# Another order of work for the first four chunks, with weights by tiles of 64 columns and masks in three operations

### What is the reference?

```python
state = np.zeros((B, H, D, D), dtype=np.float32)
for t in range(S):
    kt, vt, rt = (k[:, :, t], v[:, :, t], r[:, :, t])
    cur = np.einsum('bhd,bhe->bhde', u[None] * kt, vt)
    y[:, :, t] = np.einsum('bhd,bhde->bhe', rt, state + cur)
    state = w[None, :, :, None] * state + np.einsum('bhd,bhe->bhde', kt, vt)
x = y.transpose(0, 2, 1, 3).reshape(B * S, H * D)
x = (x @ w_a * (x @ w_b)) @ w_out            # 384 -> 1536 -> 384
h = x @ w_in2                                # 384 -> 2048
out = (h * np.clip(h + 3.0, 0.0, 6.0) / 6.0) @ w_out2
```

### Which lines change?

Four things are changed together. On every engine the work of the first four chunks stands in another order, with other places for the splitting of the weights, and with 7 of the 20 matmuls of `keep_warm` left after the flag; the first product of chunk 1 moves behind the scale of chunk 0. The diagonal of the second half of chunk 3 is written by Pool in one operation (`late_diagonal`) in place of four on ScalarE. `mask` takes three operations instead of four, with masks laid out for it. `weights` takes tiles of 64 keys instead of 32, for all 24 chunks. Beside that, `up1` waits for the pieces of weights of its own matrix alone.

```diff
@@ -63,7 +63,7 @@
     CHUNKS = TILES * B
     EM, ER = 32, D - 32
     PARTS = 4
-    MASKS = 4
+    MASKS = 3
     WIDE = 3 * H * D + H * EM
     assert N1 == GROUPS * PB and FIRST * P == 2 * PIECE and DM <= PIECE
     assert CH == P and B * CH == TOK and S == TILES * CH and MID % FINE == 0
@@ -121,7 +121,7 @@
         with ExitStack() as att:
             rkT = sb("rkT", [P, RING, 2, NP, CH], of=att)
             nat = sb("nat", [P, RING, WIDE], of=att)
-            masks_sb = sb("masks_sb", [P, 4, P], of=att)
+            masks_sb = sb("masks_sb", [P, 2 * P + (1 + NP) * MID], of=att)
             u_all = sb("u_all", [P, H, D], of=att)
             w_u_col = sb("w_u_col", [P, 3, NP], of=att)
             own_first = sb("own_first", [P, B, H], of=att)
@@ -151,7 +151,7 @@
         s_sc = sem("rk_scaled")
         s_P, s_A = sem("weights_in_psum"), sem("weights_masked")
         s_rk, s_rku, s_kh = sem("rk_product"), sem("rku_ready"), sem("k_hat_ready")
-        s_own, s_diag = sem("own_ready"), sem("diagonal_set")
+        s_own, s_diag, s_diag_pool = sem("own_ready"), sem("diagonal_set"), sem("diagonal_set_by_pool")
         s_delta, s_dec, s_state = sem("state_increment"), sem("state_decayed"), sem("state_ready")
         s_y = sem("y_in_psum")
         s_gen = sem("general_done")
@@ -313,7 +313,9 @@
         outT_v = outT.rearrange("(c p) t -> p c t", p=P)
         st = stage[:].rearrange("p (c t) -> p c t", c=KC)
 
-        id_sb, causal_sb = [masks_sb[:, g] for g in range(2)], masks_sb[:, 2:4].bitcast(I32)
+        id_sb = [masks_sb[:, g * P:(g + 1) * P] for g in range(2)]
+        sees_early = masks_sb[:, 2 * P:2 * P + MID].bitcast(I32)
+        sees_late = masks_sb[:, 2 * P + MID:].bitcast(I32).rearrange("s (h t) -> s h t", h=NP)
         w_col, u_col = w_u_col[:, 0], w_u_col[:, 1:3].rearrange("d a b -> d (a b)")
         fine = power[:, :, 0:FINE + 1]
         coarse = power[:, :, ::FINE]
@@ -391,7 +393,7 @@
                 eng.wait_ge(s_frk[q], 16)
             for q in range(2):
                 eng.wait_ge(s_fv[q], 16)
-            eng.wait_ge(s_prod, 2)
+            eng.wait_ge(s_prod, 1)
 
         def sync_fast(sp):
             load_piece(sp, 0)
@@ -472,20 +474,31 @@
 
         def late_product(pool, q):
             pool.wait_ge(s_frk[q], 16)
-            pool.wait_ge(s_sc, 2)
+            pool.wait_ge(s_sc, q)
             pool.wait_ge(s_own_ps, q - 1)
             nc.gpsimd.tensor_tensor(out=prod[0:W2, q % 2], in0=rk_at(q)[0:W2, 0], in1=rk_at(q)[0:W2, 1],
                                     op=ALU.mult).then_inc(s_late_prod, 1)
+
+        def late_diagonal(pool):
+
+            pool.wait_ge(s_own_first, B)
+            shape = [P, 2, NP // 2, CH]
+            mine = own_first[:, B - 1].rearrange("s (g h z) -> s g h z", g=2, z=2)[:, :, :, 1:2]
+            ones = masks_sb[:, 0:2 * P].rearrange("s (g t) -> s g t", g=2)
+            nc.gpsimd.tensor_tensor(out=A_at(B - 1, 1).rearrange("s (g h) t -> s g h t", g=2),
+                                    in0=ones.unsqueeze(2).to_broadcast(shape), in1=mine.to_broadcast(shape),
+                                    op=ALU.mult).then_inc(s_diag_pool, 1)
 
         def pool_fast(pool):
             late_product(pool, 2)
             late_product(pool, 3)
             pool.wait_ge(s_sc, B)
-            for m in range(STAGES):
-                cut_low(pool, m)
+            late_diagonal(pool)
+            cut_low(pool, 0)
+            cut_low(pool, 1)
             pool.wait_ge(s_steps, 3)
             table(nc.gpsimd, tab_sT[0:W2], coarse_s[0:W2, :, ::-1], fine[0:W2, :, FINE - 1::-1]).then_inc(s_tab_sT, 1)
-            for m in range(STAGES, EARLY):
+            for m in range(2, EARLY):
                 cut_low(pool, m)
             decayed(pool, B)
             for t in range(TILES - 1):
@@ -536,13 +549,12 @@
                     for pair, part in places:
                         early, late = p, NP // 2 + pair
                         blocks = slice(late, late + 1) if first_key else slice(early, late + 1, late - early)
-                        for some in range(0, MID, EM):
-                            for half in range(2):
-                                rows = slice(HP * half, HP * half + D)
-                                out = weights_ps(q)[part + some:part + some + EM, half, blocks, :]
-                                keys = rk_at(q)[rows, 1, pair, first_key + some:first_key + some + EM]
-                                steps = rk_at(q)[rows, 0, pair, first_key:CH].rearrange("d (b t) -> d b t", t=MID)
-                                mm = pe.matmul(out, keys, steps, start=True, stop=True, skip_group_check=True)
+                        for half in range(2):
+                            rows = slice(HP * half, HP * half + D)
+                            keys = rk_at(q)[rows, 1, pair, first_key:first_key + MID]
+                            steps = rk_at(q)[rows, 0, pair, first_key:CH].rearrange("d (b t) -> d b t", t=MID)
+                            mm = pe.matmul(weights_ps(q)[part:part + MID, half, blocks, :], keys, steps,
+                                           start=True, stop=True, skip_group_check=True)
             mm.then_inc(s_P, 1)
 
         def own_of_first(pe, q):
@@ -632,10 +644,10 @@
                     pe.wait_ge(s_x_cut, B * (t + 1))
                 if n >= 1:
                     pe.wait_ge(s_act1, n)
-                if t == 0 and i in ready_up1:
-                    pe.wait_ge(s_w_cut, ready_up1[i])
             elif n >= 1:
                 pe.wait_ge(s_g, n)
+            if t == 0 and i in ready_up1:
+                pe.wait_ge(s_w_cut, ready_up1[i] - KC * (1 - m))
             cols = slice(i % PB * P, (i % PB + 1) * P)
             order = [(c, a, b) for c in range(KC) for a, b in PRODUCTS]
             if n == 0 and m == 0:
@@ -692,21 +704,19 @@
 
         def tensor_fast(pe):
             own_of_first(pe, 0)
-            keep_warm(pe, 4)
             own_of_first(pe, 1)
-            keep_warm(pe, 4)
             weights(pe, 0)
             weights(pe, 1)
+            own_of_first(pe, 2)
             outputs(pe, 0)
-            own_of_first(pe, 2)
-            outputs(pe, 1)
             weights(pe, 2)
             own_of_first(pe, 3)
+            outputs(pe, 1)
             weights(pe, 3)
             outputs(pe, 2)
-            keep_warm(pe, 8)
+            keep_warm(pe, 5)
             outputs(pe, 3)
-            keep_warm(pe, 4)
+            keep_warm(pe, 2)
             tensor_layer1(pe, True)
             tensor_layer2(pe)
@@ -767,7 +777,6 @@
                     act.wait_ge(s_own_first, q + 1)
                 else:
                     act.wait_ge(s_own, q - B + 1)
-                if q >= B:
                     act.wait_ge(s_y, q - 1)
             mine = own_first[:, q] if q < B else own[:, q % 2]
             for p in range(NP):
@@ -906,24 +915,23 @@
             def own_and_diagonal(q):
                 act.wait_ge(s_own_ps, q + 1)
                 nc.scalar.activation(own_first[:, q], own_ps(q), ACT.Copy).then_inc(s_own_first, 1)
-                for half in range(2):
+                for half in range(2 if q < B - 1 else 1):
                     diagonal(act, q, half)
 
             own_and_diagonal(0)
             own_and_diagonal(1)
-            for m in range(4):
-                cut_high(act, m)
+            cut_high(act, 0)
+            cut_high(act, 1)
             own_and_diagonal(2)
             x_high(act, 0, True)
+            own_and_diagonal(3)
             x_high(act, 1, True)
-            own_and_diagonal(3)
-            for m in range(4, STAGES):
-                cut_high(act, m)
+            cut_high(act, 2)
             x_high(act, 2, True)
-            cut_high(act, STAGES)
-            cut_high(act, STAGES + 1)
+            cut_high(act, 3)
+            cut_high(act, 4)
             x_high(act, 3, True)
-            for m in range(STAGES + 2, EARLY):
+            for m in range(5, EARLY):
                 cut_high(act, m)
             scalar_layer1(act, True)
             scalar_layer2(act)
@@ -961,21 +969,21 @@
 
         def own_weight(dve, q):
             dve.wait_ge(s_rku, q - B + 1)
-            dve.wait_ge(s_diag, 2 * (q - 1))
+            dve.wait_ge(s_diag, 2 * q - 3)
             dve.tensor_reduce(own[:, q % 2], r_nat(q), AX.X, ALU.add).then_inc(s_own, 1)
 
         def mask(dve, q):
             dve.wait_ge(s_P, q + 1)
-            dve.wait_ge(s_diag, 2 * q + 2)
-            early, late = slice(0, MID), slice(MID, CH)
+            dve.wait_ge(s_diag, 2 * q + 2 if q < B - 1 else 2 * q + 1)
+            if q >= B - 1:
+                dve.wait_ge(s_diag_pool, 1)
+            dve.copy_predicated(A_of(q)[:, :, :, MID:CH], sees_late.unsqueeze(1).to_broadcast([P, 2, NP, MID]),
+                                weights_ps(q)[:, :, NP // 2:, :]).then_inc(s_A, 1)
             for g in range(2):
-                pairs = slice(NP // 2 * g, NP // 2 * (g + 1))
```

(27 more changed lines are left out.)

### What did one profiled run look like?

How to read it: one execution, slowest core, us unless ns; L and a number is a source line. 1 busy time by engine, 2 the same in 40 slices (tenths; PEclk the granted TensorE clock), 3 DMA queues, 4 the chain that set the end, 5 groups by cost and what they waited for, 6 DMA issues and landing times.

```text
span 932.0 us, 16764 instructions
## 1 busy us (share of the span) xinstructions
PE 920.1 (99%) x7216; PEld 758.0 (81%) x7216; DVE 372.8 (40%) x638; ACT 329.6 (35%) x652; POOL 178.7 (19%) x160
## 2 busy tenths in 40 slices
PE   7999999999999999999999999999999999999997
PEld 6888888888888888888888888888888888888886
DVE  6655434434452444333332344343343343343332
ACT  4654322432333233334222243343343333333332
POOL 2877201210211111100555580000000000000000
PEclk8999999999999999999999999999999999999999
DMA  9552302221112113013211120100200100100001
GB/s 294 178 154 79 101 35 70 85 80 47 64 52 86 52 52 104 34 56 117 93 52 48 54 94 1 34 35 0 68 1 1 69 0 10 59 1 1 34 1 38
DMA packets 24050, 56.68 MB, mean 61 GB/s; under 512 B 2336, under 2 KB 8096, under 8 KB 23968
## 3 DMA queue, kind: packets, MB, share of 16 engines
q1 hardware_dynamic: 19568, 46.87, 15.6%
q10 hardware_dynamic: 4400, 8.65, 2.4%
HBM read 46.08 MB, written 9.44 MB: 60 GB/s over the span
## 4 chain that ended last, share of the span: by engine, by line
PE 97%; DVE 1%; DMA 0%; ACT 0%; issue 0%; SPq 0%; DVEq 0%
PE up_ps L646 32%; PE up_ps L724 21%; PE acc_ps L660 16%; PE acc_ps L738 11%; PE att_ps L738 11%; PE att_ps L545 2%; PE att_ps L609 1%; PE att_ps L604 1%; PE att_ps L574 1%; PE att_ps L590 1%; PE att_ps L598 1%; DMA first_rk<-in_rk_turned 0%; PE acc_ps L559 0%; PE up_ps L684 0%; PE up_ps L545 0%
## 5 line engine op out<-in xcount | busy, mean ns | idle before, releaser
L646 PE MATMUL up_ps<-x_cut,w_up 128*128 128x512 f32 x1296 | 307.4, 391 | 0.0
L646 PEld LDWEIGHTS up_ps<-x_cut,w_up 128*128 128x128 f32 x1296 | 241.8, 188 | 52.6 <-issue 3.0
L841 ACT ACTIVATE g_cut<-tmp 128x512 fp32r<-128x512 f32 x168 | 106.2, 632 | 214.5 <-DVE tmp L1055 141.9
L1063 DVE SCALAR_TENSOR_TENSOR g_cut<-tmp,g_cut 128x512 fp32r<-128x512 f32 x168 | 125.3, 746 | 117.6 <-ACT g_cut L841 117.6
L660 PE MATMUL acc_ps<-g_cut,w_down 128*128 128x512 f32 x648 | 157.3, 390 | 0.0
L660 PEld LDWEIGHTS acc_ps<-g_cut,w_down 128*128 128x128 f32 x648 | 121.3, 188 | 26.0 <-issue 0.8
L1057 DVE SCALAR_TENSOR_TENSOR tmp<-tmp,up_ps 128x512 f32<-128x512 f32 x96 | 66.1, 688 | 181.7 <-ACT tmp L835 181.7
L835 ACT ACTIVATE tmp<-up_ps,three 128x512 f32<-128x512 f32 x96 | 66.2, 690 | 171.1 <-PE up_ps L724 171.1
L1055 DVE TENSOR_TENSOR tmp<-tmp,up_ps 128x512 f32<-128x512 f32 x72 | 49.5, 688 | 172.8 <-PE up_ps L646 172.7
L724 PE MATMUL up_ps<-x_cut,w_up 128*128 128x512 f32 x432 | 105.7, 389 | 0.0
L724 PE MATMUL up_ps<-x_cut,w_in_first 128*128 128x512 f32 x432 | 105.4, 389 | 0.0
(11 more groups left out here) (110 smaller groups left out, 562.0 us busy)
## 6 DMA issues: line engine op xcount, KB each, us to landing
nat<-in_natural SPq DMA_DIRECT2D x20, 704.0 KB, 5.5
rkT<-in_rk_turned SPq DMA_DIRECT2D x20, 448.0 KB, 4.0
w_raw<-in_moe_w_out SPq DMA_DIRECT2D x28, 192.0 KB, 2.5
layer_out_T<-stage ACTq DMA_DIRECT2D x6, 768.0 KB, 3.4
x_cut<-layer_out_T SPq DMA_DIRECT2D x6, 768.0 KB, 4.3
outT<-stage ACTq DMA_DIRECT2D x5, 768.0 KB, 3.4
w_raw<-in_moe_w_in SPq DMA_DIRECT2D x12, 256.0 KB, 4.0
first_rk<-in_rk_turned SPq DMA_DIRECT2D x4, 448.0 KB, 6.7
```

Source lines behind the costliest of these rows:

```text
L646: mm = pe.matmul(up_ps[:, m, :], w_up[i // PB][:, a, m, c, cols], x_cut[:, t % 2, b, c, :], start=(z == 0), stop=(z == len(order) - 1))
L841: nc.scalar.activation(g_cut[:, n % GR, HI, :], tmp[:, n % 2, :], ACT.Copy, scale=1.0 if n < TILES * N1 else 1.0 / 6.0).then_inc(s_gh, 1)
L1063: dve.scalar_tensor_tensor(out=lo, in0=tmp[:, n % 2, :], scalar=1.0 if n < TILES * N1 else 1.0 / 6.0, in1=hi.bitcast(F32), op0=ALU.mult, o ...
```

### What were the times without the change?

| | |
|---|---|
| median of three runs | 934.0 us |
| the profiled execution | 933.77 us, span 932.0 us |
| TensorE matmul busy | 920.1 us (99% of the span) |
| TensorE weight load busy | 758.0 us (81%) |
| VectorE / ScalarE / Pool busy | 372.8 / 329.6 / 178.7 us |
| first matmul of layer 1 on the chain | 30.07 us |
| TensorE busy in 0 to 5.85, 5.85 to 13.38 us | 4.37, 5.97 us |
| TensorE busy in 13.38 to 20.59, 20.59 to 30.07 us | 4.85, 8.85 us |

### What did the forecast say?

The prediction took TensorE to bound the kernel from about 30 us on. From 934 us it took 4 us for an earlier layer 1 and 3 us for shorter weights, giving 927 us, range 922.5 to 931.0.

### Did it help?

The kernel now needs 0.57% less time.

The changed kernel takes 929.46 us, the median of five runs (927.22 to 930.67), against 934.0 us before: a ratio of 0.9943, 95% interval 0.9925 to 0.9962, so 4.5 us less. The profiled execution took 929.92 us, with a span of 928.1 us against 932.0 us. Single runs of one kernel lie up to 5 us apart in what follows, and the experiments show why: the first 30 us do not go the same way each time.

The account below looks back on a forecast made before the run.

Parts of the forecast that it names:

- an earlier start: First four chunks, ahead of layer 1: the new order lets layer 1 begin earlier, 4 us less.
- shorter weights: Weights of the 20 later chunks on TensorE: 32 matmul records instead of 64, 3 us less, possibly nothing or 6.
- bound by TensorE from 30 us on: From about 30 us on: TensorE sets the time, busy 279.72 of 280.00 us between 120 and 400 us.
- layer 1 would begin near 24 us: End of the prologue: outputs 3, one copy and one residue lead to layer 1 at about 24 us, against 30.07 us.
- 4 us of the 6 kept: Start of layer 1: two thirds of the 6 us gained count, for longer TensorE gaps and less warming work.
- the chain was reckoned over ScalarE, Pool and VectorE: Prologue: last ScalarE diagonal near 19 us, Pool's half diagonal beside it, VectorE's mask of chunk 3 ends near 21.8 us.
- that loss on the first matmuls of layer 1: Begin of layer 1: first matmuls at half clock give back 1 to 2 us of the earlier start.
- what is gained at the start stays to the end: After the prologue: only layer 1's begin, 30.07 us, and TensorE's own work can move the end; 4 us counted.
- the weights of a woven chunk would save 0.15 us: Weights of each of 20 chunks, 1.05 us on TensorE: half the excess over streaming goes, 3 us in all.
- The worse case that was named: Tiles of 64: each load stands before its matmul, 0.4 us more per chunk, cold start; 938 us, slower 0.06.

Follow-up runs that it names:

- with warming: The changed kernel with four warming matmuls put back behind the own weights of chunk 0; 929.45 us, ratio 0.993 to the kernel before.

### Why the prediction of 927 us, within 922.5 to 931.0 us, held, and where its sum did not

The time came in the range, 929.46 us, and the sign was right. The sum of 4 us from an earlier start and 3 us from shorter weights was too large: 4.5 us were measured. That the time lies so near is in part luck. The new order, put at 4 us, gave 2.5 us alone and nothing on top of the tiles; the tiles, put at 3 us, gave about 8 us alone, by the estimate below more than half of it at the start, where nothing had been expected of them.

**The main cause.** The tiles of 64 keys are what makes the kernel faster. Put alone into the kernel before, they gave 0.9915 and, on another chip, 0.9922 of its time, about 8 us; the whole change gave 0.9943 and 0.9942. The new order alone gave 0.9973, 2.5 us, and on top of the tiles nothing: side by side the tiles alone took 927.51 us and the whole change 929.42 us, 1.9 us that the runs do not quite separate.

Where the 8 us lie is an estimate from spans. From the begin of layer 1 to the end the profile before has 902.2 us, those of the tiles alone 899.0 and 898.9 us, those of the whole change 901.0 and 901.6 us. Taken from the median spans beside the experiments (934.3 and 933.5 us, 925.6 and 925.7 us, 927.6 us), layer 1 begins near 32 us before, near 27 us with the tiles alone, and near 26 us with the whole change. So about 3 of the 8 us are behind the begin of layer 1 and about 5 ahead of it. On top of the tiles the new order takes away less than 1 us of the start and adds 2.0 to 2.7 us behind it.

**That the kernel is bound by TensorE from 30 us on** was right. From the weights of chunk 4 to those of chunk 23 all profiles with tiles of 64 took the same 384.5 us, whatever the first 45 us had been. So a time saved or lost before chunk 4 is the time of the end.

**That layer 1 would begin near 24 us, with 4 us of the 6 kept,** was too large. It began 2.7 us earlier in the first profile (27.1 against 29.8 us) and 4.6 us earlier in a second. ScalarE's eight diagonals for each chunk, Pool's half diagonal (1.04 us) and the masks of chunk 3 (0.75 us for the large one, 0.90 us for the two small ones) cost about what was reckoned. But the chain was reckoned over ScalarE, Pool and VectorE, and in the changed kernel it lies on TensorE alone from 9.32 to 26.52 us: the last mask waited for the weights of chunk 3, which ended at 23.1 us, and not for the last diagonals. What was left out is TensorE at half clock: after an idle stretch of 1.53 us before 9.32 us the granted clock was 0.50 to past 21 us, the weights of a chunk took 1.56 us, and the diagonals of the last chunk ended at 21.3 us and not near 19 us. The prediction had put that loss on the first matmuls of layer 1; these ran at full clock, 2.35 us for nine, as before (2.33 us). The Trainium skill, in "TensorE: Matmul & The Clock Gate", section on the HAM clock gate, has a binary clock, 1.2 or 2.4 GHz; the stretches of 0.50 and 1.00 here agree.

**That what is gained at the start stays to the end** was the step that failed. The stretch from the begin of layer 1 to chunk 4 grew from 16.0 us to 17.8 us, and to 18.4 us where layer 1 began still earlier. The first piece of `w_down` was issued at 29.5 us before and after and could be cut at 36.0 us in both, although layer 1 began 2.7 us earlier. It stands behind 1.15 MB for chunk 5, and all of that behind Pool, which frees the buffers, and which in the new order cuts its first piece at 21.15 us, after its half diagonal, and not at 17.95 us. That the time is the same in both is chance; what holds is the place beside layer 1. The issue came 2.4 to 2.6 us after the begin of layer 1 in the four profiles of the new order with these loads, and 0.4 to 1.2 us ahead of it in the three of the old. ScalarE works in order and stood 4.13 us on it, and 27 matmuls of TensorE took 8.3 us instead of 6.3. With chunk 5's loads issued behind the pieces, and the same begin of layer 1, they took 6.59 us against 8.51, and the span was 1.5 us shorter (925.3 against 926.8 us). The median of that kernel, 928.79 us, is only 0.7 us lower, which its spread of 3.5 us hides. How much of the lateness is Pool's was not tested.

**That the weights of a woven chunk would save 0.15 us, 3 us in all,** was right in mechanism and too large: with only the tiles different, chunk 4 to 23 fell from 386.2 to 384.5 us, 0.085 us a chunk, 1.7 us. The row of weights itself became 0.15 us shorter on TensorE (0.98 to 0.83 us), as forecast, but the chunks followed each other by only 0.1 us less. A load of 32 columns took 106 ns in the mean and one of 64 columns 133 ns, so two small ones give way to one that is not much longer in itself. But the loads follow each other closely: 64 records in 0.98 us are 15 ns each, 32 records in 0.83 us are 26 ns each, so per column little is saved. The Trainium skill, same page, section "LDWEIGHTS (loading the stationary operand)", puts a load at its columns divided by 1.2, in ns; for 32 columns more that is 27 ns, and the rows give 27 ns. Only the difference agrees; the records themselves are some 80 ns longer than by that rule. The worse case that was named, four parts of the array that stand behind their loads, did not come. Its price of 938 us was also added up wrong: 0.4 us for each of 20 chunks are 8 us, and 934 and 8 with nothing gained at the start are 942 us; 938 us still keeps the 4 us that this case was to lose.

**What was not seen at all** is that the tiles also shorten the start in the old order: layer 1 began at 26.5 us instead of 29.8 us, and a pause of 2.36 us at "issue" in the outputs of chunk 0 was gone. Four chunks of weights, 0.15 us less each, make only 0.6 us of it. Why the pause vanished with the smaller number of instructions stays open. The likeliest reason in the traces is a wait for TensorE's own program: a packet of 16 KB of it was on its way from 14.2 to 15.2 us, as TensorE stood (14.24 to 16.60 us), and with the tiles of 64 TensorE had 56 matmul records less behind it when its packet came, and did not stop. No run tested it. That the medians differ by some 8 us and the profiled spans by 6.5 us is the spread of the kernel before: its profiled 932.0 us were at the low end of its spans (931.7 to 937.1 us beside the experiments).

The two parts overlap: each removes waiting of the same prologue, and 2.5 us and 8 us did not add up to 10.

### What carries over to other kernels?

A bundle of changes is worth its parts only if they do not take the same wait: time each alone on one chip before the sum is believed. When a stage is made to begin earlier, look at what it consumes first and at when that lands: a load that was just in time becomes the wait. In one pair of profiles, moving a larger load behind it in the queue took that wait away. Engines that work in order pass such a wait on to everybody behind them.

### What did the runs show of the hardware beyond what was expected?

- TensorE's speed in the first 25 us differs between executions of one kernel: the same eight warming records took 1.16 or 2.08 us, and layer 1 began at 26.5 or 31.0 us. A single profile of such a prologue is one draw.
- The granted clock of a profile can miss it. The second profile of the changed kernel reads 1.00 in each stretch from 6 us on (below), while a chunk's weights there took 1.56 us and later, at 20.36 us, 0.90 us:

```profile
12.00:15.00 3.00, 3.00 (x58) 2.87 (x52) 2.37 (x4) 2.41 (x9) 0.10 (x1) 1.00 1.06 396
```

```profile
10.88 1.56 PE L556 MATMUL up_ps<-first_rk 48*64 48x128 f32 x32
...
20.36 0.90 PE L556 MATMUL att_ps<-first_rk 48*64 48x128 f32 x32
```

  The Trainium skill, "TensorE: Matmul & The Clock Gate", section "Seeing it yourself", says that the clock gate's events in a trace have been "observed to be unreliable"; here the durations of equal rows are the better witness.
- In the prologue TensorE at 1.2 GHz took 1.56 us for a chunk's weights (the first profile of the changed kernel, granted clock 0.50) against 0.90 us at 2.4 GHz (with warming, granted clock 1.00), a factor of 1.7 and not 2.
- TensorE's program arrives while it runs, in packets of 16 KB: with 1536 matmuls and loads less in all there were six packets less, about 64 bytes for each.
